# Attention with top-32 selection: every third tile's mask made on GpSimd

**Trace summary.** The page is one execution under the profiler, slowest core; times in us unless marked ns, Lnnn a source line. Parts: engine busy times, 40 slices in busy tenths (PEclk is TensorE's granted clock), DMA queues, the critical chain, the costliest instruction groups (busy, mean ns, idle before and its releaser), DMA issues. The chain is left out here.

```text
span 1117.4 us, 20955 instructions
## 1 busy us (share of the span) xinstructions
PE 921.9 (83%) x6187; PEld 782.7 (70%) x6187; DVE 768.3 (69%) x3404; ACT 573.1 (51%) x1298; POOL 318.2 (28%) x308
## 2 busy tenths in 40 slices
PE   5777777777777777775945999999999999999985
PEld 3666656666666666654735889888898989888874
DVE  6999999999999999995963344352625334352523
ACT  5888888888888888882403221221212122321211
POOL 3444444444444444443422011111111111441101
PEclk9999999999999999997957999999999999999997
DMA  2101111110110111002623000000010002201000
GB/s 68 35 24 34 34 35 34 34 35 13 33 33 26 34 34 35 12 1 83 241 75 114 20 10 29 20 19 20 18 38 9 28 19 94 94 19 30 9 10 8
DMA packets 38186, 43.55 MB, mean 39 GB/s; under 512 B 24785, under 2 KB 24785, under 8 KB 38098
## 3 DMA queue, kind: packets, MB, share of 16 engines
q1 hardware_dynamic: 34738, 32.06, 9.0%
q0 software_dynamic: 3360, 10.49, 2.8%
HBM read 70.84 MB, written 9.96 MB: 72 GB/s over the span
## 5 line engine op out<-in xcount | busy, mean ns | idle before, releaser
L262 POOL TENSOR_TENSOR rests<-score,side 128x576 f32<-128x576 f32 x144 | 203.5, 1414 | 300.4 <-ACT side L292 300.4
L360 DVE MAX8 cand<-score 128x8 f32<-128x72 f32 x1152 | 228.1, 223 | 8.0 <-ACT score L284 7.9
L443 PE MATMUL bank<-v_sb,prob_t 128*128 128x129 f32 (+1 forms) x1440 | 213.0, 285 | 0.0
L434 PE MATMUL bank<-ident,prob 128*128 128x128 f32 x720 | 111.3, 286 | 119.6 <-DVE prob L404 119.6
L443 PEld LDWEIGHTS bank<-v_sb,prob_t 128*128 128x128 f32 (+1 forms) x1440 | 183.2, 190 | 17.6
L434 PEld LDWEIGHTS bank<-ident,prob 128*128 128x128 f32 x720 | 76.9, 142 | 168.1 <-DVE prob L404 167.8
L292 ACT ACTIVATE side<-score,bounds 128x576 f32<-128x576 f32 x144 | 111.7, 776 | 46.4 <-DVE bounds L399 46.4
L404 DVE SCALAR_TENSOR_TENSOR prob<-score,bounds,prob 128x576 f32<-128x576 f32 x144 | 115.4, 801 | 0.1
L425 PE MATMUL bank<-k_sb,q_sb 64*128 64x288 f32 (+1 forms) x576 | 104.6, 434 | 7.8 <-DMA k_sb<-k_t 6.2
L303 ACT ACTIVATE prob<-score,neg_max 128x576 f32<-128x576 f32 x144 | 109.5, 760 | 0.1
L376 DVE MAX8 top<-rests 128x8 f32<-128x576 f32 x144 | 107.0, 743 | 1.9 <-POOL rests L262 1.9
(11 more groups left out here) (178 smaller groups left out, 1890.5 us busy)
## 6 DMA issues: line engine op xcount, KB each, us to landing
raw<-w SPq DMA_DIRECT2D x22, 2048.0 KB
q_sb<-q_t SPq DMA_DIRECT2D x16, 320.0 KB, 3.0
k_sb<-k_t SPq DMA_DIRECT2D x16, 288.0 KB, 3.3
v_sb<-v SPq DMA_DIRECT2D x32, 128.0 KB, 2.3
x_rows<-x_n SPq DMA_DIRECT2D x16, 256.0 KB
win_sb<-w_in SPq DMA_DIRECT2D x1, 2048.0 KB, 7.9
wout_sb<-w_out SPq DMA_DIRECT2D x1, 2048.0 KB, 13.5
v_sb<-v SPq DMA_DIRECT2D x32, 16.0 KB, 2.2
```

The lines of the kernel that those rows point to most:

```text
L262: pool.tensor_tensor(rests[:, s % 2, :], score[:, s % SB, :], side[:, s % 2, :], ALU.mult).then_inc(rested, 1)
L360: ins = dve.max(cand[:, sa % 2, 8 * n:8 * n + 8], score[:, sa % SB, n * CW:(n + 1) * CW])
L434: ins = pe.transpose(turned_ps[:, c * P:(c + 1) * P], prob[:, s % PB, c * P:(c + 1) * P], ident[:, :])
L443: ins = pe.matmul(out_ps[s % 2], prob_t[0:k, s % 2, c, :], v_sb[s // NT][0:k, c, :], start=(c == 0), stop=(c == KC - 1))
```

**Old kernel.**

| | before |
|---|---|
| time, median of 3 runs | 1118.82 us (1118.36 to 1119.55) |
| the profiled execution: its own time / its span | 1119.09 us / 1117.4 us |
| attention (`attend_quick`) within the span | about 0 to 514 us |
| TensorE matmul busy, whole span | 921.9 us |
| VectorE busy, whole span | 768.3 us |
| ScalarE busy, whole span | 573.1 us |
| GpSimd busy, whole span | 318.2 us |
| VectorE masks, line 404: 144 of them | 115.4 us, 801 ns each |
| GpSimd products, line 262: 144 of them | 203.5 us, 1414 ns each |

**Computes.**

```python
def _attn_ref(q, k, v):                       # q, k, v: (4, 8, 576, 64) float32
    top_k = 32
    scale = 1.0 / np.sqrt(D)
    scores = scale * np.matmul(q, k.transpose(0, 1, 3, 2))
    kth = np.partition(scores, -top_k, axis=-1)[..., -top_k:-top_k + 1]
    mask = scores >= kth
    scores = np.where(mask, scores, -1000000000.0)
    scores = scores - np.max(scores, axis=-1, keepdims=True)
    attn = np.exp(scores)
    attn = attn / (np.sum(attn, axis=-1, keepdims=True) + 1e-09)
    return np.matmul(attn, v).astype(np.float32)

def reference(**kwargs):
    attn_out = _attn_ref(q, k, v)
    x = attn_out.transpose(0, 2, 1, 3).reshape(B * S, H * D)
    x = _moe_ref(x=x, ...)      # 2304 tokens, one of 8 experts each: relu(x @ w1[e]) @ w2[e]
    return _moe2_ref(x=x, ...)  # x @ w_in, times its softmax, layer norm, @ w_out
```

**Modification.** The tiles with t % 3 == 2, 48 of 144, are masked on GpSimd, in two instructions: a comparison of the scores with the 32nd value, written over the scores, and a product of that with the exponentials. GpSimd does this for tile t-1 after its product of line 262 for tile t. The other 96 tiles stay with VectorE. Tiles masked by VectorE are counted on `kept` and those masked by GpSimd on `kept_pool`; whoever waited for `kept` now waits for both counts.

```diff
--- before.py
+++ after.py
@@ -214,12 +214,23 @@
         rested = sem("rested")
         rest_found = sem("rest_found")
         picked = sem("picked")
-        kept = sem("kept")
+        kept, kept_pool, marked = sem("kept"), sem("kept_pool"), sem("marked")
         exped = sem("exped")
         turned = sem("turned")
         turned_sb = sem("turned_sb")
         summed = sem("summed")
         out_saved = sem("out_saved")
+
+        def by_pool(t):
+            return t % 3 == 2
+
+        def pool_before(t):
+            return t // 3
+
+        def wait_kept(eng, t):
+
+            at_least(eng, kept, t + 1 - pool_before(t + 1))
+            at_least(eng, kept_pool, pool_before(t + 1))
 
         block = ctx.enter_context(nc.Block())
 
@@ -273,14 +284,25 @@
             pool.iota(g["counts"][:, :], pattern=[[2, TOPK - SURE + 1]], base=S - 2 * TOPK, channel_multiplier=0,
                       allow_small_or_imprecise_dtypes=True).then_inc(const_set, 1)
             pool.wait_ge(const_set, g["N_CONST"])
+            def mask(t, s):
+
+                wait_all(pool, (picked, t + 1), (exped, t + 1))
+                pool.tensor_scalar(score[:, s % SB, :], score[:, s % SB, :], g["thr"][:, t:t + 1], None, ALU.is_ge).then_inc(marked, 1)
+                pool.wait_ge(marked, pool_before(t) + 1)
+                pool.tensor_tensor(prob[:, s % PB, 0:S], prob[:, s % PB, 0:S], score[:, s % SB, :], ALU.mult).then_inc(kept_pool, 1)
+
             for t in range(TILES):
                 rest(t, t % WRAP)
+                if t and by_pool(t - 1):
+                    mask(t - 1, (t - 1) % WRAP)
+            mask(TILES - 1, (TILES - 1) % WRAP)
 
         @block.scalar
         def _(act):
             def save_scores(t, s):
                 act.wait_ge(scored, t + 1)
-                at_least(act, kept, t - SB + 1)
+                if t >= SB:
+                    wait_kept(act, t - SB)
                 act.activation(score[:, s % SB, :].rearrange("p (b s) -> p b s", b=2),
                                score_ps[s % 2][:, :, 0:HALF], ACT.Copy).then_inc(saved, 1)
 
@@ -399,7 +421,7 @@
                     dve.tensor_scalar(g["edge"][:, c:c + 1], top[:, jc, SURE - 1:SURE], EDGE, None, ALU.mult).then_inc(edge_ready, 1)
                 if chunks:
                     candidates(7).then_inc(cand_done, 1)
-                if rest:
+                if rest and not by_pool(t):
                     wait_all(dve, (picked, t + 1), (exped, t + 1))
                     dve.scalar_tensor_tensor(out=prob[:, s % PB, 0:S], in0=score[:, s % SB, :], scalar=g["thr"][:, t:t + 1],
                                              in1=prob[:, s % PB, 0:S], op0=ALU.is_ge, op1=ALU.mult).then_inc(kept, 1)
@@ -407,7 +429,7 @@
             dve.wait_ge(const_set, g["N_CONST"])
             for t in range(-3, TILES):
                 step(t, t % WRAP, rest=t >= 0, chain=0 <= t + 2 < TILES, chunks=t + 3 < TILES)
-            dve.wait_ge(kept, TILES)
+            wait_kept(dve, TILES - 1)
 
         @block.tensor
         def _(pe):
@@ -428,7 +450,7 @@
                             ins.then_inc(scored, 1)
 
             def turn(t, s):
-                pe.wait_ge(kept, t + 1)
+                wait_kept(pe, t)
                 at_least(pe, turned_sb, t)
                 for c in range(KC):
                     ins = pe.transpose(turned_ps[:, c * P:(c + 1) * P], prob[:, s % PB, c * P:(c + 1) * P], ident[:, :])
```

**Outcome.** New time over old: 1.0326, so slower.

The changed kernel takes 1160.42 us (median of 4, 1144.75 to 1163.26) against 1118.59 us before. The ratio is 1.0326, with a 95% interval of 1.0224 to 1.0428, so it is slower by about 3%. Its runs differ from one another by more than those of the kernel before (1118.21 to 1119.55). The profiled run is the longest of the four, at 1163.26 us with a span of 1161.5 us, and the ratio leaves it out.

A forecast was written before the change was run, and what follows sets the result against it. VectorE, busy 100 of 100 us, was taken to bound attention. 48 masks at 0.59 us give back 28 us, minus 1.5 for the last tile, about 26 us off 1118.59: 1093 us forecast, range 1086 to 1112.

The forecast's parts named there:

- VectorE bounds attention: In the attention stage VectorE was taken as the bound, busy 100 of 100 us, with one tile taking 3.44 us.
- A mask taken from VectorE gives back 0.59 us of its 0.80: On VectorE in attention, line 365 could start at 305.38 instead of 305.97; 48 times 0.59 is 28 us.
- GpSimd has room: In attention, GpSimd's comparison takes 0.8 to 1.4 us, its product 1.41; three tiles need about 7 us of 9.7.
- ScalarE absorbs the delay and TensorE has more room: Transpose up to 1.3 us late, ScalarE stalls up to 0.6; three tiles need 9.6 us of 9.7; TensorE has more room.
- The last tile costs 1.5 us at the end of attention: Tile 143, the last in attention, is masked by GpSimd and costs about 1.5 us at the drain.
- The rival: GpSimd's line 262 product and VectorE's two-input masks delay each other, losing 0.8 us per three tiles: 1129 us; slower, chance 0.12.

**Why the prediction was wrong.**

The forecast was 1093 us and a faster kernel; it became 1160 us. The numbers for "129 tiles" below are for the stretch from the 10th pick to the 139th, which took 445.8 us before and 482.6 after; the pick is VectorE's instruction of 0.22 us that chooses the 32nd value out of nine numbers. The steps of the prediction:

- VectorE bounds attention: right. It was busy for 100 of 100 us, and the loss showed on its list. The time of a tile, 3.44 us, came from about 495 us of GpSimd's products and idle time, which add up to 504 in its row; from start to start a tile took 3.46 us. This hardly moves the sum.
- A mask taken from VectorE gives back 0.59 us of its 0.80, 28 us in all: this step failed. It took the instructions behind the mask to stay as long as they were. In the kernel before, GpSimd's product ended 0.09 us after the start of VectorE's pick, tile after tile; the pick just met its end. Once the mask is gone the pick comes 0.59 us earlier, into the product, and waits for its end. With 48 masks left out altogether, and no GpSimd work in their place, the picks waited 21.1 us of the 25.4 saved in 129 tiles, and the kernel took 1115.13 us instead of the 1091 that 28 us would give.
- GpSimd has room: right by its busy time (67 of 100 us) and wrong as a step. The comparison took 1.72 us, not 0.8 to 1.4, and in the timeline shown GpSimd's mask was done 3.3 us after the pick, not 2.4 to 3.0. It also left out what the added work does to VectorE: with the same comparison and product made on a spare buffer, and nobody waiting for them, the kernel took 1129.91 us, 15 more than with the masks left out.
- ScalarE absorbs the delay and TensorE has more room: wrong. This was reckoned at full clock. In front of a late mask TensorE idled for 2.1 us, its granted clock was 0.91 in the stage (a mix of its two levels, 1.2 and 2.4 GHz), and five transposes took 1.30 us where the clock was down, instead of 0.77. ScalarE waited 36 us for transposes and 21 us for scores in 350 us.
- The last tile costs 1.5 us at the end of attention: too small. The span after the last pick grew from 608.2 to 611.4 us, by 3.2.
- The rival, GpSimd's products and VectorE's two-input masks holding each other up, named the mechanism, at 12% and 1129 us. It looked at the masks only. The masks waited 8.5 us in 129 tiles, the picks 48.3: an instruction of 0.22 us waits for the end of a product as one of 0.80 does.

The main cause of the missing gain, and of a kernel that is slower than before even at full clock, is that VectorE's two-input instructions wait for GpSimd's products: in 129 tiles they waited 56.8 us, against 25.4 us of mask time saved. The second cause is that the masks come late while TensorE's clock keeps falling (0.91 in the stage), which lengthens these waits and adds others. Ten useless transposes in front of each late mask held the clock near 1.00, with the masks as late as before, and took the kernel from 1160.42 to 1138.50 us. So of the 67 us between forecast and result 45 are there at full clock, and about 22 hang on the clock. At full clock the waits were 33.7 + 6.9 = 40.6 us in 129 tiles: the 25.4 us saved, and 15 us more. The remaining 5 us by which that kernel was slower than the one before lie outside those 129 tiles.

The step from 1115 us, with the masks left out, to 1160 thus has three parts: 15 us for GpSimd's reading work, with its signal early; 9 us more for the late masks at full clock; 22 us for the clock. The clock fell without late masks too, to 0.95 with the masks left out and 0.97 with the signal early, and cost nothing there: three tiles took the same time with a fall and without. In the changed kernel they took 10.6 us without and 11.2 to 12.8 with one, or right behind one. With GpSimd's mask work replaced by memsets that read nothing and raise the count as late, they took 10.4 us without a fall and 11.0 to 11.6 with one. So it is late masks and a fallen clock together that cost the 22 us.

The two causes are not independent, and neither is a share to be taken off alone. With the pick made a one-input minimum and VectorE's masks replaced by one-input maxima, so that nothing on VectorE waits inside an instruction, the changed kernel took 59 us more for the 129 tiles than the kernel before with the same replacements, at a clock of 0.86. With ten transposes before each late mask as well it took 7 us more.

The Trainium skill, "SBUF — State Buffer", section "SBUF: two separate sides", states that VectorE and GpSimd share a pair of ports as an exclusive lock, held for a whole instruction, and that a VectorE instruction with two SBUF inputs is held up by a GpSimd instruction that reads SBUF. By that rule picks and masks wait for the end of GpSimd's products, and one-input maxima don't: the trace agrees for the products, with a pick of 1.43 us that ends 0.02 us after the product and maxima that stay at 0.74 us. It would have made the phase of the pick, and not only that of the mask, a term of the sum.

What stays open: why the clock was 0.95 with the masks left out, though TensorE had no late mask to wait for (it idled up to 1.8 us at a time there, against 1.4 before), and what idle time it takes to bring the clock down. The share of 22 us is uncertain by the spread of the changed kernel's own runs, 18 us from the shortest to the longest: counted from the shortest it is 6 us, and between the two profiled runs the 129 tiles differ by 21.5.

**What to carry to other kernels.**

Before work goes to GpSimd, list the VectorE instructions with two tensor inputs in SBUF, the short ones too, and lay them beside GpSimd's products in the timeline: one that just misses a product is a wait in store for any change that shifts it. Make sure that the result is not later than TensorE can bear, since an idle gap can cost it the clock on top of the gap. An engine busy for 100 of 100 us may be waiting inside its instructions: compare counts and mean durations, not busy shares. Here 100 us held 538 VectorE instructions instead of 581, in nearly the same busy time.

**What the runs showed of the hardware.**

- GpSimd's comparison, one tensor input and a scalar for each partition, 128x576 float32, took 1.72 us, against 1.41 us for a product of two such tensors. The Trainium skill, "GPSIMD Engine Reference", section "Engine selection", calls one-input instructions roughly line-rate on GpSimd; the measurement decides, and here this one is the slower of the two.
- In the changed kernel that comparison did not hold VectorE's picks up: the four picks that began while it ran, with 0.33 us of it left in the mean, took 0.22 us each. The section on the two sides of SBUF in the Trainium skill, "SBUF — State Buffer", would let any GpSimd instruction that reads SBUF hold them up; in these four cases none did, which is few. With GpSimd's comparison and product replaced by memsets, which read nothing, none of the 43 picks that ran beside a memset was held up.
- A kernel can get faster with more work: 480 transposes into a tile that is overwritten afterwards took 22 us off the changed kernel's median, 1160.42 us.
- With the pick made a one-input minimum the changed kernel took 1127.73 to 1168.10 us in four runs, and in one of them, of 1144.56 us, it went from 20.53 us for six tiles to over 22 in mid-stage as the clock fell, and did not come back.
